# Splitting the output weights and the first two chunks of x in the perceptron's last batch, into places of second-layer weights that are done

**Profiler page.** How to read it: one execution, slowest core, us unless ns; L and a number is a source line. 1 busy time by engine, 2 the same in 40 slices (tenths; PEclk the granted TensorE clock), 3 DMA queues, 4 the chain that set the end, 5 groups by cost and what they waited for, 6 DMA issues and landing times. The chain is left out here.

```text
span 888.5 us, 19413 instructions
## 1 busy us (share of the span) xinstructions
PE 857.3 (96%) x7104; PEld 787.6 (89%) x7104; DVE 447.1 (50%) x981; ACT 386.6 (44%) x933; POOL 408.5 (46%) x306
## 2 busy tenths in 40 slices
PE   5999999999999989999999999999999999859998
PEld 4888888888888859999999999999999999859897
DVE  6888888888888855311241122411233131592331
ACT  5888888888888833221111211112112121432431
POOL 5997777667771020056083550835509164470000
PEclk9999999999999999999999999999999999979999
DMA  7544333433332002300000000000000100212311
GB/s 171 120 107 107 78 78 101 112 100 78 78 78 76 12 13 84 84 1 27 1 1 27 2 28 2 1 27 1 27 1 1 51 24 28 101 52 76 113 63 72
DMA packets 27734, 49.03 MB, mean 55 GB/s; under 512 B 5344, under 2 KB 14112, under 8 KB 27680
## 3 DMA queue, kind: packets, MB, share of 16 engines
q1 hardware_dynamic: 24944, 43.54, 18.2%
q10 hardware_dynamic: 2736, 4.72, 1.4%
HBM read 38.81 MB, written 8.85 MB: 54 GB/s over the span
## 5 line engine op out<-in xcount | busy, mean ns | idle before, releaser
L847 DVE SCALAR_TENSOR_TENSOR h_lo<-psum,h_hi 128x288 fp32r<-128x288 f32 x128 | 58.6, 458 | 297.4 <-ACT h_hi L787 297.4
L787 ACT ACTIVATE h_hi<-psum 128x288 fp32r<-128x288 f32 x128 | 52.7, 412 | 262.5 <-PE psum L725 262.5
L723 PE MATMUL psum<-u_split,w_hi 128*128 128x288 f32 x512 | 158.6, 310 | 4.2 <-PEq L165 3.1
L724 PE MATMUL psum<-u_split,w_hi 128*128 128x288 f32 x512 | 152.9, 299 | 0.0
L725 PE MATMUL psum<-u_split,w_lo 128*128 128x288 f32 x512 | 152.9, 299 | 0.0
L738 PE MATMUL psum<-h_lo,w_hi 128*128 128x288 f32 x512 | 151.0, 295 | 0.0
L739 PE MATMUL psum<-h_hi,w_lo 128*128 128x288 f32 x512 | 150.9, 295 | 0.0
L737 PE MATMUL psum<-h_hi,w_hi 128*128 128x288 f32 x512 | 150.6, 294 | 0.0
L498 DVE TENSOR_REDUCE neg_max<-psum 128x1 f32<-128x576 f32 (+1 forms) x160 | 120.7, 754 | 28.7 <-PE psum L284 25.1
L507 DVE SCALAR_TENSOR_TENSOR probs<-psum,thresh,exp_scores 128x576 f32<-128x576 f32 (+1 forms) x160 | 128.1, 801 | 0.8 <-ACT exp_scores L398 0.8
L283 PE MATMUL psum<-qk_split 128*128 128x288 f32 (+1 forms) x320 | 106.7, 348 | 10.4 <-DVE qk_split L486 9.4
(11 more groups left out here) (108 smaller groups left out, 1568.1 us busy)
## 6 DMA issues: line engine op xcount, KB each, us to landing
qk_raw<-in_qk SPq DMA_DIRECT2D x60, 288.0 KB, 4.8
out<-o_sb ACTq DMA_DIRECT2D x18, 256.0 KB, 2.0
w_stage<-in_w SPq DMA_DIRECT2D x16, 256.0 KB, 2.7
v_main<-in_v SPq DMA_DIRECT2D x16, 256.0 KB, 2.7
conv<-in_w SPq DMA_DIRECT2D x16, 256.0 KB, 2.6
conv_dram<-conv SPq DMA_DIRECT2D x7, 576.0 KB, 2.8
gates<-conv_dram SPq DMA_DIRECT2D x7, 576.0 KB, 3.8
probs<-in_qk SPq DMA_DIRECT2D x4, 288.0 KB, 4.8
```

The source lines that it names most:

```text
L723: nc.tensor.matmul(out, w1_hi[:, cols], u_hi[:, half, d], start=(d == 0), stop=False)
L724: nc.tensor.matmul(out, w1_hi[:, cols], u_lo[:, half, d], start=False, stop=False)
```

**Starting point.**

- runs (us): 890.07, 887.07, 891.19; median 890.07
- span of the profiled execution: 888.5 us (its own time is one of such runs; the span is 1.6 us under their median)
- mean granted TensorE clock: 0.987
- TensorE busy: 857.3 us
- VectorE, ScalarE, GpSimd busy: 447.1, 386.6, 408.5 us
- last stage: about 767 to 888.5 us

**Reference program.**

```python
u = x + (x.transpose(0, 2, 1) @ U @ V).transpose(0, 2, 1)      # x: 4 x 576 x 512
x = u + np.maximum(u @ w_ch1, 0.0) @ w_ch2                     # 512 -> 2048 -> 512
gate = 1 / (1 + exp(-gate_pre))      # gate_pre: causal convolution of x over 5 rows
out = (gate * (x @ w_val)) @ w_out                             # both 512 x 512
```

**Modification.** Memory: `w2` is kept in two tensors. The first nine blocks (`w2a_hi`, `w2a_lo`) have places that outlive the stage (they lie over attention's `qk_raw` and `qk_split`); seven others (`w2b`) go with it. `freed_parts` names views of `w2a` for `w_out` (blocks 0 to 3) and for two chunks of x (blocks 4 to 8). Last batch: SP loads `w_out` behind `w_val` through the same two staging places; ACT and DVE split it in units 22 to 25, and x of chunks 0 and 1 in units 28 to 31, a quarter of either chunk in each. Last stage: no loads and splits of `w_out`, none of x for chunks 0 and 1; the first chunk's matmuls are in the order of the other chunks.

The diff's core:

```diff
+FA = 9
...
+def freed_parts(w2a):
+    rest = w2a[:, DB:FA].rearrange("p a b -> p (a b)")[:, 0:2 * DB * CHUNK]
+    return w2a[:, 0:DB], rest.rearrange("p (c d t) -> p c d t", c=2, d=DB)
...
-    w2_hi = sb("w2_hi", [P, FB, DM], F32R)
-    w2_lo = sb("w2_lo", [P, FB, DM], F32R)
+    w2b_hi = sb("w2b_hi", [P, FB - FA, DM], F32R)
+    w2b_lo = sb("w2b_lo", [P, FB - FA, DM], F32R)
+    w_out_hi, x_hi = freed_parts(w2a_hi)
+    w_out_lo, x_lo = freed_parts(w2a_lo)
...
-                    for k in range(DB):
+                    for k in range(2 * DB):
                         until(sp, w_val_ready, k - 1)
-                        sp.dma_start(w_val_stage[:, k % 2], w_val[k * P:(k + 1) * P]).then_inc(w_val_in[k % 2], 16)
+                        rows = w_val[k * P:(k + 1) * P] if k < DB else w_out[(k - DB) * P:(k - DB + 1) * P]
+                        sp.dma_start(w_val_stage[:, k % 2], rows).then_inc(w_val_in[k % 2], 16)
...
+            def x_high(d):
+                for c in range(2):
+                    nc.scalar.copy(x_hi[:, c, d], chunk_cols(x_t, c, d)).then_inc(first_x_hi, 1)
...
                     hidden_high(b, u)
...
-                    if last and FB + 2 <= u < FB + 6:
+                    if last and FB + 2 <= u < FB + 2 + 2 * DB:
                         w_val_high(u - FB - 2)
+                    if last and FB + FA + 3 <= u < FB + FA + 3 + DB:
+                        x_high(u - FB - FA - 3)
...
+            def x_low(d):
+                dve.wait_ge(first_x_hi, 2 * d + 2)
+                for c in range(2):
+                    nc.vector.tensor_tensor(x_lo[:, c, d], chunk_cols(x_t, c, d), x_hi[:, c, d].bitcast(F32),
+                                            ALU.subtract)
...
-                if c == 0:
-                    for d in range(DB):
-                        sp.dma_start(raw[:, d], w_out[d * P:(d + 1) * P]).then_inc(w_in[d], 16)
...
-                turns = [(k, d) for k in range(DB) for d in range(DB)]
-                for k, d in turns if c == 0 else sorted(turns, key=lambda turn: turn[1]):
-                    until(pe, x_ready, c * DB + k + 1)
+                for d, k in itertools.product(range(DB), repeat=2):
+                    until(pe, x_ready, (c - 2) * DB + k + 1)
...
-            x_high(0)
-            x_high(1)
             sigmoid(0)
-            for k in range(DB):
-                act.wait_ge(w_in[k], 16)
-                nc.scalar.copy(w_out_hi[:, k], raw[:, k]).then_inc(w_hi_done, 1)
...
-            x_low(0)
-            x_low(1)
-            multiply(0)
-            for k in range(DB):
-                dve.wait_ge(w_hi_done, k + 1)
-                nc.vector.tensor_tensor(w_out_lo[:, k], raw[:, k], w_out_hi[:, k].bitcast(F32),
-                                        ALU.subtract).then_inc(w_ready, 1)
             for c in range(CHUNKS):
-                if c:
-                    multiply(c)
+                multiply(c)
```

More of the change, by code:

```diff
@@ L10 @@
+import itertools
 from contextlib import ExitStack
@@ L618, in mixing_and_perceptron, with w2_rows, late_rows @@
     conv_step = sem("conv_step"); conv_out = sem("conv_out")
+    first_x_hi = sem("first_x_hi")
+    def w2_rows(first, rest, f):
+        return first[:, f] if f < FA else rest[:, f - FA]
+    def late_rows(val, out, k):
+        return val[:, k * DM:(k + 1) * DM] if k < DB else out[:, k - DB]
     def x_cols(b, d, half):
@@ L736, in output @@
                         until(pe, x2_done, b * 2 * DB + (half - 1) * DB + d + 1)
-                    nc.tensor.matmul(out, w2_hi[:, f, cols], h_hi[:, u % 2], start=(f == 0), stop=False)
-                    nc.tensor.matmul(out, w2_hi[:, f, cols], h_lo[:, u % 2], start=False, stop=False)
-                    mm = nc.tensor.matmul(out, w2_lo[:, f, cols], h_hi[:, u % 2], start=False, stop=(f == FB - 1))
+                    nc.tensor.matmul(out, hi[:, cols], h_hi[:, u % 2], start=(f == 0), stop=False)
+                    nc.tensor.matmul(out, hi[:, cols], h_lo[:, u % 2], start=False, stop=False)
+                    mm = nc.tensor.matmul(out, lo[:, cols], h_hi[:, u % 2], start=False, stop=(f == FB - 1))
                     if f == FB - 1:
@@ L864, in w_val_low @@
                 dve.wait_ge(w_val_hi_done, k + 1)
-                cols = slice(k * DM, (k + 1) * DM)
-                nc.vector.tensor_tensor(w_val_lo[:, cols], w_val_stage[:, k % 2], w_val_hi[:, cols].bitcast(F32),
+                nc.vector.tensor_tensor(late_rows(w_val_lo, w_out_lo, k), w_val_stage[:, k % 2],
+                                        late_rows(w_val_hi, w_out_hi, k).bitcast(F32),
                                         ALU.subtract).then_inc(w_val_ready, 1)
+            def x_low(d):
[3 more added lines that the diff above has]
+                                            ALU.subtract)
             def batch(b, first, last):
@@ L877, in batch @@
                         w2_low(u + 1)
-                    if last and FB + 2 <= u < FB + 6:
+                    if last and FB + 2 <= u < FB + 2 + 2 * DB:
                         w_val_low(u - FB - 2)
+                    if last and FB + FA + 3 <= u < FB + FA + 3 + DB:
+                        x_low(u - FB - FA - 3)
                     if 2 <= u < 6:
@@ L912, in convolution, with gated_output @@
                 n += 1
-def gated_output(nc, ctx, w_val_hi, w_val_lo, w_out, cw, conv_dram, out, psum, x_t):
+def gated_output(nc, ctx, w_val_hi, w_val_lo, w2a, cw, conv_dram, out, psum, x_t):
     sb = lambda name, shape, dt=F32: ctx.enter_context(nc.sbuf_tensor(name, shape, dt))
@@ L919, in gated_output @@
     BLOCKS = B * S // P
[L921 to L925, removed]
+    w_out_hi, x_hi = freed_parts(w2a[0])
+    w_out_lo, x_lo = freed_parts(w2a[1])
     gates = sb("gates", [P, 2, DB, CHUNK])
@@ L1063, in x_low @@
                 for d in range(DB):
-                    until(dve, x_hi_done, c * DB + d + 1)
+                    until(dve, x_hi_done, (c - 2) * DB + d + 1)
                     nc.vector.tensor_tensor(x_lo[:, c % 2, d], chunk_cols(x_t, c, d), x_hi[:, c % 2, d].bitcast(F32),
@@ L1120, in build @@
             [("u_split", [P, 2, 2, DB, CHUNK], F32R)])
+        heads, (w2a_hi, w2a_lo) = overlay(
+            nc, ctx,
+            [("qk_raw", [P, 2, 2, S], F32), ("qk_split", [P, 6, 2, S], F32R)],
+            [("w2a_hi", [P, FA, DM], F32R), ("w2a_lo", [P, FA, DM], F32R)])
         cw = ctx.enter_context(nc.sbuf_tensor("cw", [P, DB, 5], F32))
@@ L1128, in build @@
                 attention(nc, stage, qk, v, tau, w1, u4, v4, w2, conv_w, psum, x_t, w1_hi, w1_lo, ident, mixing,
-                          u_split, (w1_stage, v_tail, probs, e_sb), conv, cw)
+                          u_split, (w1_stage, v_tail, probs, e_sb), conv, cw, heads)
             with ExitStack() as stage:
                 mixing_and_perceptron(nc, stage, w2, w_val, conv_dram, psum, x_t, w1_hi, w1_lo, ident, mixing,
-                                      u_split, (w_val_hi, w_val_stage, w_val_lo), conv, cw)
+                                      u_split, (w_val_hi, w_val_stage, w_val_lo), conv, cw, (w2a_hi, w2a_lo), w_out)
         with ExitStack() as stage:
-            gated_output(nc, stage, w_val_hi, w_val_lo, w_out, cw, conv_dram, out, psum, x_t)
+            gated_output(nc, stage, w_val_hi, w_val_lo, (w2a_hi, w2a_lo), cw, conv_dram, out, psum, x_t)
 def kernel(q, k, v, tau, moe_U, moe_V, moe_w_ch1, moe_w_ch2, moe2_w_val, moe2_conv_w, moe2_w_out):
```

19 lines of the change are left out of this document (9 added, 10 removed).

**Forecast.** TensorE, busy 857.3 of 888.5 us, was taken as the bound, waiting on VectorE's chain at the last stage's start. Chunk 2 starting at 789.9 instead of 803.5 gains 13.6 us: 890.07 - 13.6 = 876.5 us, range 872.5 to 880.5.

**After the run.** Faster: a run takes 1.5% less time than it did.

| | before | after |
|---|---|---|
| median of the runs (us) | 890.46 (887.07 to 891.19, 4 runs) | 876.34 (875.38 to 877.30, 4 runs) |
| ratio | | 0.9851, 95% interval 0.9835 to 0.9867 |
| span of the profiled execution | 888.5 | 874.1 |
| mean granted clock | 0.987 | 0.996 |

A forecast was written before the change was run, and what follows sets the result against it.

The forecast's parts named there:

- New start: Last stage's opening: TensorE no longer waits for x_lo, starts its first value matmul at 767.45, idle 0.85 us.
- rival 2: Clock also falls at the hand-over into the last stage; chunk 0 ends 1.5 us later, 878.0 us; chance 0.22.
- First chunk and gate: Last stage: sigmoid ends at 772.8, just early enough; chunk 0's last product starts at 774.0, chunk 2's x_lo at 774.47.
- Chain: VectorE after chunk 0's products: four x_lo 5.80 us, gv_lo 2.48, first projection at 782.80, TensorE waits 2.55 us.
- Projections: First two projections of the last stage: 5.5 us at full clock plus 1.6 for a half-clock spell, 7.1 us.
- rival 1: Clock does not fall at the new 2.55 us gap before the projections; gain 15.2 us, 874.9 us; chance 0.12.
- the sum's own split: Gain of 13.6 us up to chunk 2: 12.5 us from the shorter chain, 1.1 us from less time at lower clock.
- From there the stage runs as after 803.47: From chunk 2's first matmul to the end, the last stage was to run as in the kernel before.
- Put into the last batch: Splits of w_out (units 22 to 25) and x (units 28 to 31) are hidden there and cost nothing.

The follow-up runs named there:

- double: The changed kernel with the splits of x in units 28 to 31 done twice, the second time into places nobody reads; span 876.3 us.
- conv_late: The changed kernel with GpSimd's last convolution waiting for the first gv_lo; 873.13 us, ratio 0.9826 to the kernel before.
- gv_place: The changed kernel with 6144 bytes a partition ahead of the last stage's gates, so gv_hi and gv_lo lie as in the kernel before; span 874.3 us.
- busy_pool: The changed kernel with 15 more GpSimd multiplications, results unread, after the seventh chunk's convolution in the last batch; span 872.8 us.
- pad_w: The changed kernel with every tensor from the freed places on moved by 32 bytes (w_out at 32, gv_hi at 0 modulo 64); span 875.1 us.

**Why the prediction was right.**

**New start.** Forecast 0.85 us of idle TensorE and a first matmul 0.05 to 0.1 us after the other engines; measured 0.83 and 0.05. The clock stayed up, as in the forecast and against rival 2. `double` shows that rival's mechanism, at 2.0 us.

**First chunk and gate.** The gate was ready 5.5 us after the stage's start (772.1 against 766.64), and the forecast had 5.4; the last product and x_lo followed as said, x_lo 7.2 us after the start (forecast 7.1).

**Chain.** Forecast: four x_lo 5.80, gv_lo 2.48, first projection 15.4 us after the start, TensorE waiting 2.55. Measured 5.58, 2.30, 15.04 and 2.0. Each is a little shorter; the first x_lo of the four took 1.03 us and the others 1.4 to 1.7, so probably GpSimd's operations stood otherwise against VectorE's. conv_late shows that they are long only for GpSimd.

**Projections.** This is the step that failed: "I take this, the nearest row: 8 of the 24 matmuls in 3.4 us at 0.43 instead of 0.23, +1.6 us, so 7.1 us". They took 5.71 us, as in rival 1, which had a chance of 0.12. With the chain's 0.4 us that is the 1.8 us by which start to chunk 2 (20.75) beat the sum (789.9 - 767.36 = 22.5; the forecast's 22.4 counts from TensorE's own start). By the sum's own split, the shorter chain gave 12.9 us for 12.5 and the projections at full clock 2.5 us for 1.1. The trace had gaps of 2.3 and 2.4 us (the spell after the first, from 770.1 to 773.5, is in the trace and not in the earlier trace rows, which the forecast cites for it), and gv_place shows that with 2.0 the term of 1.6 us is real in some executions: a chance and not a fixed price. The rule of the Trainium skill (TensorE: Matmul & The Clock Gate, "HAM oscillation — how this bites in real kernels"), by which such a gap costs nothing, agrees with six kernels and disagrees with the kernel before, gv_place and `double`.

**"From there the stage runs as after 803.47".** This failed as well, by 1.65 us the other way: the projections' matmuls became 3% slower (0.2344 us for 0.2267) in the new places. The prediction costed the freed places at nothing and did not say so. That error and the one on the clock cancel, so that the total of 13.6 us came so close is in part luck.

**Put into the last batch.** Right: no unit longer, w_out's loads and splits in time, the seventh chunk's store issued at 744.58 for 743.91, the residual ended 0.8 us after the last matmul was issued, as before. busy_pool and double show how much room there was: a pair of 2.5 us is free in units 28 to 30, and a second pair of copies and subtractions in the last unit is not.

**The 0.7 us before the last stage.** Not forecast and not explained. The stage's start varies from 765.3 to 767.5 us over the kernels here. Most of that arises before the change does anything: TensorE's first `h_hi` matmul stands at 334.7 to 337.0 us, and from there to the last stage's start it is 430.2 to 430.7 us in all kernels but `double` (431.7). In part it is the clock: at a gap of 3.06 us at attention's end it fell to half for 3.4 us in six kernels and for 6.8 in the others. Before and after both have 6.8, so that is not their 0.7 us, of which 0.45 lie ahead of that first matmul and 0.3 behind it.

**What to carry to other kernels.**

When a stage opens with an engine preparing operands for TensorE, count what that engine does before the first consumer, link by link: splits moved to where it idles under a TensorE-bound stretch are worth their full chained length, less what becomes late next. VectorE's subtractions of two SBUF operands, one straight after another, cost about two to four times as much beside a working GpSimd (1.36 us becomes 2.3 to 2.6, 0.39 becomes 1.4), while a lone one of 0.69 us in the last batch cost no more, so the cheapest further step may be to hold GpSimd's own work back until the tight chain is through. And reusing a place in memory is not free by itself: time the matmuls that stream from it before and after.

**What the runs showed that I had not expected.**

A matmul's cost went with where its operands lie: with 512 columns 0.227 us in the old places and 0.232 to 0.234 in the new ones, at the same clock, with the same instructions and no wait; with 288 columns 0.1324 us before, 0.1331 to 0.1334 in the new places and 0.1343 in pad_w. And the clock fell after a gap of 2.0 us in two kernels (gv_place and `double`) and not in six others.
